# A separate run of 192 rows for layer 2's first expert, placed between the two expert layers

## The diff under test

The tokens that layer 1 passes by have their final features already when layer 1 is routed. The change routes layer 2 for them then, and the first 192 of them that pick layer 2's expert 0 become a run of their own. Its rows are gathered and turned during layer 1's last expert, its two products are issued between the layers, beside the chain of layer 2's routing. The first place of layer 2 shrinks from 352 to 192 rows, and takes the remaining tokens of expert 0, with the same split weights. For this the logit sums of the attention stage cover 17 columns instead of 9 (a later sum over all tiles goes away), the routing of layer 1 carries a ninth set and a second softmax, VectorE marks the handled tokens, half of one split of the second weights goes to GpSimd, and the check for dropped tokens moves to the end.

```diff
-    L2 = Layer(E, [352, 384, 352, 328, 312, 304, 288, 272], CAP, w1b, w2b, E * L1.nt)
+    L2 = Layer(E, [192, 384, 352, 328, 312, 304, 288, 272], CAP, w1b, w2b)
+    EARLY = 192
+    runs = []
+    for e in range(E):
+        runs.append(Run(L1, e, L1.sizes[e], runs))
+    early = Run(L2, 0, EARLY, runs, early=True)
+    runs.append(early)
+    for e in range(E):
+        runs.append(Run(L2, e, L2.sizes[e], runs))
...
+            # class Run: n rows; two matmuls per product where the halves stand side by side
+            self.paired = n <= 256
+            self.stacked = not self.turned and self.rest <= HALF
+            self.fresh = not before or before[-1].g != self.g
...
             # GpSimd
+            for f in range(FC // 2, FC):
+                pool.wait_ge(w2_hi, FC * E + f + 1)
+                G.tensor_tensor(w2l[:, f, :], w2raw[E % 2][:, f, :], w2h[:, f, :].bitcast(F32), ALU.subtract)\
+                    .then_inc(w2_lo_pool, 1)
+            overflow.run(L1, overflow_rows, overflow.ask(L1))
+            scatter(early, 0)
+            pool.wait_ge(placed, 2)
+            pool.wait_ge(w_out, 16 * (NT // J) * 2)
+            gather(runs2[0])
+            for t in range(1, len(early.tiles)):
+                scatter(early, t)
+            gather(runs2[1])
...
             # ScalarE
+            up(early)
             exps(2)
-
+            result(early, 0)
+            lows_beside(early)
+            result(early, 1)
             for half in range(2):
-                features(L2, 0, half)
+                features(runs2[0], half)
...
             # VectorE
-                last = V.tensor_reduce(lg[:, tiles, :], glt[:, tiles, :, 0:E + 1].rearrange("p t h c -> p t c h"), AX.X,
+                last = V.tensor_reduce(lg[:, tiles, 0:GH], glt[:, tiles, :, :].rearrange("p t h c -> p t c h"), AX.X,
                                        ALU.add)
...
-            def base_logits():
-                V.tensor_reduce(lgb[:], glt[:, :, :, E + 1:GH].rearrange("p t h c -> p t c h"), AX.X, ALU.add)\
-                    .then_inc(lgb_sb, 1)
...
+            def early_tokens():
+                V.tensor_copy(early_rows_of[:], tab_ps[:, E * L1.nt:SETS * L1.nt])
+                V.tensor_scalar(early_count[:], cnt_ps[:, E:SETS], float(EARLY), None, ALU.min)
+                steps.then(V.tensor_tensor(by_half(upto[:]), by_half(incl[:, E, :]), offs_of(E), ALU.add))
+                steps.then(V.scalar_tensor_tensor(handled[:], upto[:], float(EARLY), pick[:, E, :], ALU.is_le, ALU.mult))
+                V.tensor_scalar(upto[:], upto[:], float(EARLY), None, ALU.min)
+                steps.then(V.scalar_tensor_tensor(emin2[:], handled[:].unsqueeze(2).to_broadcast([P, NT, E]), float(BIG),
+                                                  emin[:], ALU.mult, ALU.add))
...
+            result(runs1[-1])
+            result_logits(runs1[-1])
+            up(early)
+            for w in range(2):
+                dve.wait_ge(y_out[w], 16 * (early.r0 // 2))
+            overflow.run(L1, overflow_math, overflow.ask(L1))
 
             dve.wait_ge(lgd_in, 16 * (NT // J))
-            steps.then(V.tensor_tensor(lgd, lgd, lgb[:], ALU.add))
-            route(L2, lgd)
...
+            steps.then(V.tensor_tensor(lgd, lgd, lgb, ALU.add))
+            route(L2)
+            know(L2)
+            drops()
+            add_lows(early)
+            for half in range(2):
+                features(runs2[0], half)
...
             # TensorE
-            turned_back(E - 1, E - 1)
-            overflow.run(L1, overflow_products)
-
-            keep_warm(TR[0], 35)
-            place(L2)
+            for x in runs1:
+                up(x)
+                for half in range(2):
+                    features(runs[x.h + 1], half)
...
+            turned_back(runs1[-1], runs1[-1])
+            up(early)
+            overflow.run(L1, overflow_products, overflow.ask(L1))
+            down(early, 0, range(0, 2))
+            offsets(L2)
+            down(early, 0, range(2, FC))
+            table(L2)
+            down(early, 1)
+            keep_warm(HID[1], 8)
             for half in range(2):
-                features(L2, 0, half)
+                features(runs2[0], half)
                 keep_warm(Y[0], 2 + 2 * half)
...
```

More of the change, by code:

```diff
@@ L41, in build, with __init__ @@
     class Layer:
-        def __init__(self, first, sizes, region, w1, w2, before):
+        def __init__(self, first, sizes, region, w1, w2):
             self.first, self.sizes, self.region = first, sizes, region
             self.n = max(sizes)
-            self.tiles = [[(s, min(P, n - s)) for s in range(0, n, P)] for n in sizes]
-            self.nt = len(self.tiles[0])
+            self.nt = (self.n + P - 1) // P
             self.w1, self.w2 = w1, w2
-            self.results = before
-            self.group = 2 if self.n <= 256 else 1
-            self.groups = KC // self.group
-            self.turned = first * (KC // 2)
-            self.more = (region - min(sizes) + BLOCK - 1) // BLOCK
@@ L59, in build @@
-    L1 = Layer(0, [192, 192, 176, 168, 160, 152, 152, 144], N, w1, w2, 0)
-    L2 = Layer(E, [352, 384, 352, 328, 312, 304, 288, 272], CAP, w1b, w2b, E * L1.nt)
[L61 to L64, removed]
+            self.more = (region - min(sizes) + BLOCK - 1) // BLOCK
+            assert len(sizes) == E and sizes[1:] == sorted(sizes[1:], reverse=True)
@@ new lines, in build, with __init__ @@
+    class Run:
+        def __init__(self, L, e, n, before, early=False):
+            self.L, self.e, self.n, self.early = L, e, n, early
+            self.h, self.g = len(before), L.first + e
+            self.tiles = [(s, min(P, n - s)) for s in range(0, n, P)]
+            self.full, self.rest = self.tiles[-1]
+            self.paired = n <= 256
+            self.group = 2 if self.paired else 1
+            self.groups = KC // self.group
+            self.turned = L is L1
+            self.stacked = not self.turned and self.rest <= HALF
+            self.fresh = not before or before[-1].g != self.g
+            self.groups0 = sum(x.groups for x in before)
+            self.r0 = sum(len(x.tiles) for x in before)
+            self.y0 = sum(len(x.tiles) for x in before if not x.turned)
+            self.slots = sum(len(x.tiles) for x in before if not x.turned and not x.early)
+            self.lows = sum(x.stacked for x in before)
+            self.sums = sum(FC for x in before if x.paired)
@@ L88, in build @@
     ROWS = L2.nt * XW * 4
+    ROWS1 = L1.nt * XW * 4
     HS = R1 + 2 * ROWS
@@ L108, in build @@
     hth, htl = ht[:, 0], ht[:, 1]
-    FULL = (L2.nt - 1) * P
-    assert 2 * FULL + P <= 2 * NMAX
+    assert all(2 * x.full + P <= 2 * NMAX for x in runs if x.stacked)
     assert (2 * KC + 2 * FC) * NMAX * 4 <= R1 - R0
-    L1.rows = [at(f"rows1_{u}", R1 + u * L1.nt * XW * 4, [P, L1.nt, XW]) for u in range(3)]
-    L2.rows = [at(f"rows2_{u}", R1 + u * ROWS, [P, L2.nt, XW]) for u in range(2)]
-    assert 3 * L1.nt * XW * 4 <= 2 * ROWS
+    rows1 = [at(f"rows1_{u}", R1 + u * ROWS1, [P, L1.nt, XW]) for u in range(3)]
+    rows2 = [at(f"rows2_{u}", R1 + u * ROWS, [P, L2.nt, XW]) for u in range(2)]
+    assert 3 * ROWS1 <= 2 * ROWS and ROWS <= 2 * ROWS1 and early.h % 3 == 2
     yrow = [at(f"yrow{u}", YROW + u * XW * 4, [P, XW]) for u in range(2)]
@@ L250, in build @@
         w1_lo_pool = sem("w1_lo_pool")
-        L1.rows_in, L2.rows_in = [sem(f"rows_in1_{u}") for u in range(3)], two("rows_in2_")
+        rows_in1, rows_in2 = [sem(f"rows_in1_{u}") for u in range(3)], two("rows_in2_")
         t_done, xt_hi, xt_lo = sem("t_done"), sem("xt_hi"), sem("xt_lo")
@@ L289, in run @@
                     eng.sem_inc(held, 1)
-        def rows_landed(L, e):
-            return 16 * L.nt * (e // len(L.rows) + 1)
+        for x in runs:
+            ring = runs[:E + 1] if x.h <= E else runs2
+            u = x.h % 3 if x.h <= E else x.e % 2
+            x.rows = (rows1 if x.h <= E else rows2)[u]
+            x.rows_in = (rows_in1 if x.h <= E else rows_in2)[u]
+            x.landed = 16 * sum(len(y.tiles) for y in ring if y.h <= x.h and (x.h - y.h) % (3 if x.h <= E else 2) == 0)
+            x.where = early_rows_of[:] if x.early else x.L.rows_of[:, x.e * x.L.nt:(x.e + 1) * x.L.nt]
         def token_rows(t):
@@ L303, in w1_split, with w2_split, hidden_high, hidden_low @@
             eng.wait_ge(w1_lo, KC * (g + 1) - KC // 2 * min(g, E))
[L305 to L316, removed]
-            return htl[:, f, s:s + n]
[L319 to L326, removed]
+        def w2_split(eng, g, f):
+            if g > E or g == E and f >= FC // 2:
+                eng.wait_ge(w2_lo_pool, FC // 2 if g > E else f - FC // 2 + 1)
+            eng.wait_ge(w2_lo, FC * g + (f + 1 if g < E else min(f + 1, FC // 2) if g == E else f + 1 - FC // 2))
+        def hidden_high(x, f, s, n):
+            return hx[:, f, s:s + n] if x.stacked else hth[:, f, s:s + n]
+        def hidden_low(x, f, s, n):
+            if x.stacked:
```

(184 more changed lines are left out.)

477 lines of the change are left out of this document (236 added, 241 removed).

## What the kernel has to compute

```python
def _moe_ref(x, w_skip, w_gate, w1, w2):                 # layer 1
    do_compute = x @ w_skip > 0
    out = x.copy()
    xc = x[do_compute]
    logits = xc @ w_gate
    e_idx = np.argmax(logits, axis=1)
    ...                                                  # gate_w: softmax value of the pick
    for e in range(E):
        mask = e_idx == e
        h = np.maximum(xc[mask] @ w1[e], 0.0)            # 512 -> 1024
        y[mask] = gate_w[mask, None] * (h @ w2[e])       # 1024 -> 512
    out[do_compute] = xc + y
    return out

def _moe2_ref(x, w_gate, w1, w2, capacity):              # layer 2
    expert_idx = np.argmax(x @ w_gate, axis=1)
    ...                                                  # first `capacity` tokens of each expert are kept
    h = np.maximum(np.einsum('ecd,edf->ecf', disp, w1), 0.0)
    y = np.einsum('ecf,efd->ecd', h, w2)
    ...
    out[i] = gate_w[i] * y[expert_idx[i], pos[i]]        # 0 for tokens beyond the capacity

x = attention(q, k, v, g_norm)                           # 2304 x 512
return _moe2_ref(_moe_ref(x, ...), ...)
```

## Where the time went without the edit

| | before |
|---|---|
| time, median of 3 (lowest to highest) | 572.75 us (570.33 to 572.8) |
| profiled execution: its time, its span | 569.68 us, 568.0 us |
| TensorE (PE) matmul busy | 534.0 us (94%) |
| VectorE (DVE) busy | 323.9 us (57%) |
| ScalarE (ACT) busy | 278.4 us (49%) |
| GpSimd (POOL) busy | 163.1 us (29%) |
| chain that ended last, by engine | PE 81%, DVE 8%, DMA 4%, issue 2%, ACT 1%, others less |

### One profiled run, no edit

How to read it: one execution, slowest core, us unless ns; L and a number is a source line. 1 busy time by engine, 2 the same in 40 slices (tenths; PEclk the granted TensorE clock), 3 DMA queues, 4 the chain that set the end, 5 groups by cost and what they waited for, 6 DMA issues and landing times.

```text
span 568.0 us, 10250 instructions
## 1 busy us (share of the span) xinstructions
PE 534.0 (94%) x3986; PEld 482.6 (85%) x3987; DVE 323.9 (57%) x697; ACT 278.4 (49%) x601; POOL 163.1 (29%) x163
## 2 busy tenths in 40 slices
PE   7689999999999999998689999999999999999992
PEld 7577779899999999998688989898897979798981
DVE  0115999868868878877264535446262736555420
ACT  1018962567658757765004534445353535455521
POOL 6002662352362363344121021130311313030101
PEclk9798998999999999999988999999999999999997
DMA  8996332797657767640129852555536164410000
GB/s 265 394 411 235 159 130 77 229 395 284 244 188 247 257 210 270 215 151 20 26 44 334 303 213 57 207 193 167 200 110 250 52 219 160 168 59 23 14 18 15
DMA packets 46805, 102.43 MB, mean 180 GB/s; under 512 B 11531, under 2 KB 11531, under 8 KB 46752
## 3 DMA queue, kind: packets, MB, share of 16 engines
q1 hardware_dynamic: 39328, 86.23, 42.4%
q0 software_dynamic: 5536, 15.41, 8.4%
q10 hardware_dynamic: 1888, 0.07, 0.2%
HBM read 89.70 MB, written 13.51 MB: 182 GB/s over the span
## 4 chain that ended last, share of the span: by engine, by line
PE 81%; DVE 8%; DMA 4%; issue 2%; ACT 1%; SPq 1%; POOL 0%; POOLq 0%; DVEq 0%; ACTq 0%
PE bank L1206 8%; PE bank L1188 8%; PE bank L1249 7%; PE bank L1193 7%; PE bank L1192 7%; PE bank L1194 7%; PE bank L1251 7%; PE bank L1250 7%; PE bank L1169 4%; PE bank L1208 3%; PE bank L1190 3%; PE bank L1223 3%; DMA vin<-in_v 3%; PE bank L1073 3%; PE bank L1116 2%
## 5 line engine op out<-in xcount | busy, mean ns | idle before, releaser
L953 DVE TENSOR_TENSOR w2l<-w2raw,w2h 128x512 fp32r<-128x512 f32 x128 | 88.4, 691 | 38.5 <-ACT w2h L637 37.1
L504 POOL DMA_INDIRECT out_rows<-yrow,rows_of x24 | 25.5, 1063 | 207.2 <-ACT yrow L690 196.3
L1192 PE MATMUL bank<-xt,w1h 128*128 128x352 f32 (+6 forms) x256 | 79.5, 311 | 0.0
L1193 PE MATMUL bank<-xt,w1h 128*128 128x352 f32 (+6 forms) x256 | 79.5, 311 | 0.0
L1194 PE MATMUL bank<-xt,w1l 128*128 128x352 f32 (+6 forms) x256 | 79.3, 310 | 0.0
L637 ACT CAST w2h<-w2raw 128x512 fp32r<-128x512 f32 x128 | 78.4, 613 | 0.0
L1206 PE MATMUL bank<-hx,w2h 128*128 128x384 f32 (+5 forms) x256 | 69.3, 353 | 0.6 <-DVE yt L974 0.6
L1188 PE MATMUL bank<-xt,w1h 128*128 128x384 f32 (+5 forms) x256 | 68.6, 351 | 0.3 <-DVE xt L1005 0.3
L616 ACT CAST w1h<-w1raw 128x1024 fp32r<-128x1024 f32 x64 | 64.7, 1053 | 0.0
L1249 PE MATMUL bank<-w2h,hx 128*128 128x512 f32 (+2 forms) x160 | 64.4, 403 | 0.0
L1251 PE MATMUL bank<-w2h,hx 128*128 128x512 f32 (+2 forms) x160 | 63.1, 394 | 0.0
(11 more groups left out here) (149 smaller groups left out, 1009.0 us busy)
## 6 DMA issues: line engine op xcount, KB each, us to landing
w1raw<-in_moe_w SPq DMA_DIRECT2D x16, 2048.0 KB, 9.1
w2raw<-in_moe_w SPq DMA_DIRECT2D x16, 2048.0 KB, 9.4
x_dram<-xa SPq DMA_DIRECT2D x6, 792.0 KB, 3.3
qin<-in_q SPq DMA_DIRECT2D x4, 1152.0 KB, 14.5
kin<-in_k SPq DMA_DIRECT2D x3, 1152.0 KB, 17.7
vin<-in_v SPq DMA_DIRECT2D x3, 1152.0 KB, 18.7
kin<-in_k SPq DMA_DIRECT2D x2, 576.0 KB, 5.7
vin<-in_v SPq DMA_DIRECT2D x2, 576.0 KB, 6.9
```

Of the source, the lines that this page charges most:

```text
L953: V.tensor_tensor(w2l[:, f, :], w2raw[g % 2][:, f, :], w2h[:, f, :].bitcast(F32), ALU.subtract)\
L1192: T.matmul(ps, w1h[:, c, cols], xth[:, c, 0:n], start=(c == 0), stop=False)
L1193: T.matmul(ps, w1h[:, c, cols], xtl[:, c, 0:n], start=False, stop=False)
```

## Measured

Change in run time: -0.79%.

The changed kernel takes 566.83 us (median of 8, 565.39 to 569.71) against 572.77 us (8 runs, 570.33 to 573.56): a ratio of 0.9921, 95% interval 0.9898 to 0.9943. It is faster, by 3.3 to 5.8 us by that interval, that is by 0.6 to 1.0%. The profiled executions are those of 565.5 us (span 563.6) and, before, 569.68 us (span 568.0).

The account below looks back on a forecast made before the run. TensorE was taken to bound both layers, only multiplying constants between them; -13.4 off layer 2, +1.5, +0.8, +0.5, +2.7, +1.0 added and -0.5 at the end gave -7.4, so 565.3 us, range 560.5 to 570.5.

Parts of the forecast that it names:

- What leaves layer 2: Layer 2's first expert: with 192 rows instead of 352, its up and down products take 13.4 us off the path.
- Attention stage: Attention stage, paced by VectorE: each of six logit sums grows from 0.52 us by about 0.45, adding 2.7 us together.
- First routing: Layer 1's routing: being wider, it adds some 1.0 us to the path.
- the early turning in layer 1: Layer 1's last round: turning the early run's rows there adds about 1.5 us to the path.
- Between the layers: Hole before layer 2: VectorE's later routing adds 0.8 us; one gather fewer against the early run's second result adds 0.5.
- The end: End of the kernel: it may lose 0.5 us, entered in the sum as -0.5.
- The strongest way to the other side: Layer 2's second expert: TensorE waits 10 us for weights and rows, front costs 5, about 575 us; chance of slower 0.05.

## Afterwards

### Why the prediction was right, and which term was off

The forecast was 565.3 us in a range from 560.5 to 570.5; the kernel took 566.83 us instead of 572.77. **The main cause of the outcome is the one forecast: the first expert of layer 2 has 160 rows less to do after the routing, which shortens its stretch from 33.3 to 20.9 us, while the early run's products go where TensorE multiplied constants. Of these 12.4 us, 4.9 came back between the layers, 3.5 in the attention stage, the first routing and layer 1, and 0.8 after the first place.** With the first place put back to 352 rows and all else of the change kept, the kernel took 581.26 us, 10.3 more than before the change, so the early run and its preparation cost time and the smaller place alone pays for it. Term by term:

- **What leaves layer 2** (forecast 13.4 us): 12.4 in the traces, 12.3 between the changed kernel and the one with 352 rows. 0.6 of the difference is a wait of TensorE before the second expert, for which the trace names no releaser.
- **Attention stage** (forecast 2.7): a logit sum grew by 0.33 us, not 0.45. From the first sum to the last the stage took 29.2 us before and 30.8 to 30.9 in every execution with the wide sums. The step is right, 2.0 with the first sum.
- **First routing** (1.0) and **the early turning in layer 1** (1.5): 0.8 and about 1.05 us.
- **Between the layers** (forecast 0.8 for VectorE's later start on the routing, and 0.5 for one gather fewer against the early run's second result): 4.9 us. This is the term that was mis-sized, by two costs that it put at nothing; it makes 3.6 of the 4.2 us by which the profiled execution, without its varying start, fell short of the forecast. With neither cost in it the stretch is 0.3 us shorter than before the change: the routing begins 1.3 us later in it, and the way from there to layer 2's first product is 1.6 us shorter, not 0.5 longer. One gather fewer was worth more than was counted: with the place put back to 352 rows, and so a third gather and more rows to turn ahead of the first product, the stretch was 2.3 us longer.
- The first cost is VectorE's. The prediction had it begin the routing some 2.3 us after the time at which it began before; it began 5.8 us after, 3.5 of it within the stretch. I counted VectorE's hidden work as if GpSimd's weight splits ran beside it free of charge. They did not: two pairs of the pieces in which it splits hidden values took 2.33 and 2.23 us instead of 0.41 while GpSimd split. With that split cut to 8 of 512 columns all pairs took 0.4 us and the stretch fell from 37.1 to 34.5 us; with the whole split on VectorE no pair was long either, and VectorE began the routing 1.8 us sooner, although it had four splits more to do.
- The second cost is TensorE's idle time, which I let count for nothing. It idled 5.1 us, its granted clock fell from 1.00 to 0.50, and the 18 products of the early run that stand ahead of the table of row numbers then took 6.7 us instead of 4.3, which held back a table whose inputs were ready. The clock fell in this stretch before the change as well (mean 0.57 from 286 to 290 us), but on constants, and the table then ended 1.2 us after its last inputs instead of 4.5. With 18 products of constants in the gap the clock stayed at 1.00 there and the stretch fell from 37.1 to 33.8 us. With 14 of them and GpSimd's split cut as well it was 31.9 us, as before the change (32.1), and the kernel took 562.13 us beside 570.59.
- **The end** (forecast -0.5): +0.2, and +0.6 in the other experts of layer 2. **The strongest way to the other side**, layer 2's second expert waiting 10 us for weights and rows: it waited 0.6 us.

On the first of these two costs the Trainium skill, "SBUF — State Buffer", section "Who interferes with whom", says that a VectorE instruction with two inputs in SBUF contends with a GpSimd instruction that reads SBUF, that the contention is an exclusive lock, and that the order of issue decides who blocks. The traces agree: the long pieces read two SBUF tiles, and each of the four ended 0.1 to 0.2 us after a GpSimd split did (at 280.5, 281.7, 283.0 and 284.3 us beside 280.3, 281.6, 282.9 and 284.2), while VectorE's sum beside the same splits, with one input in PSUM, kept its 0.36 us. On the second, the Trainium skill, "TensorE: Matmul & The Clock Gate", section "What's actually happening", says that the half-rate state is the default and activity releases it. Here the granted clock stood at 0.50 after the idle stretch and at 1.00 with constants in it; two falls while TensorE was multiplying, told below, no run here explains.

Without the varying start the stretches of the two profiled executions differ by -3.2 us (-7.4 was forecast), the medians of all runs by -5.9; the interval (-5.8 to -3.3) does not tell which is nearer. What set the start's 54.9 to 57.9 us from one execution to the next was not tried.

### What to carry to other kernels

Moving work into a hole pays what it takes off the path behind, less what it adds to the chain that made the hole: here 12.4 us against 4.9, because the moved work sat in program order ahead of that chain on two engines, VectorE and TensorE. When a piece is handed to GpSimd to relieve VectorE, look at what VectorE reads at that moment; here four splits of some 1.3 us on GpSimd took four pieces of 0.67 us off VectorE, and with them back on VectorE it was done 1.8 us sooner. When real work replaces products of constants, keep some for the wait that is left, but no more than fit into it: 18 of them gave back 3.3 us of the stretch, 40 put the routing's first product 6.6 us behind its logits instead of 2.7 and gave back nothing.

### What was not expected of the hardware

- Beside GpSimd's splits (four in 5.4 us), VectorE's pieces with two SBUF inputs took 2.33 and 2.23 us a pair instead of 0.41; its sum with one PSUM input took 0.36 us as ever.
- After 5.1 us, and also after 3.7 us, of an idle TensorE the granted clock was 0.50, and products of 512 columns started every 0.43 us instead of 0.23. Before the change it fell after 2.8 us of idle time, when TensorE had been multiplying again for 2 us. With GpSimd's split cut and 14 products of constants in the gap it fell once more, at about 307 us, with no idle stretch over 0.8 us in the hole before it.
- A product of two 128x128 blocks of constants in plain float32 is two instructions of 0.113 us, so 40 products lasted 9.2 us.
